# Attention under two MLPs: units in fours, and contexts turned back after the division

### What is the reference?

```python
# q, k, v: (4, 8, 768, 64); mem_k, mem_v: (4, 8, 8, 64)
for c in range(nc):                                   # chunk, left_ctx, right_ctx = 32, 16, 8
    ...
    scores = scale * np.matmul(q_c, k_full.transpose(0, 1, 3, 2))
    scores = scores - np.max(scores, axis=-1, keepdims=True)
    a = np.exp(scores)
    a = a / (np.sum(a, axis=-1, keepdims=True) + 1e-09)
    out[:, :, c_start:c_end] = np.matmul(a, v_full)
...
h = x @ w_in                                          # x: (3072, 512), w_in: (512, 2048)
g = s * np.maximum(h, 0.0) ** 2 + b
x = g @ w_out                                         # w_out: (2048, 512)
h = x @ w2_in
out = (h - np.tanh(h)) @ w2_out
```

### Which lines change?

- Units go four at a time (a quad), three quads a tile: scores in steps 0, 6 and 12, the transposes two steps later, the contexts three, the turn back and the copy out four steps later.
- The transposed exponentials are taken as they are, not normalised, as the weights of the context matmuls, and v is what moves, so the contexts come out with tokens on partitions. VectorE multiplies them by the reciprocal of the sum while taking them out of PSUM, TensorE transposes the result, and ScalarE copies it into the MLP's input.
- There are 9 places for units instead of 6, and the first two quads of a tile are loaded ahead of the store that stood before them.
- The additive mask from DRAM gives way to a constant added to the few scores outside the sequence.
- The stretch ahead of tile 0 is ordered anew, in three quads.

The diff, cut to its core:

```diff
-DUOS = UNITS // 2
+QUAD = 4
+QUADS = UNITS // QUAD
 Q_COLS, K_COLS, V_COLS = CHUNKS * CHUNK, CHUNKS * KEYS, CHUNKS * HDIM
 UNIT_COLS = Q_COLS + K_COLS + V_COLS
 WCOLS = D + D
@@ -36,21 +37,18 @@
 STEPS = M + DOWN_LAG
 G_SLOTS = 4
 P_SLOTS = 2
-QKV_SLOTS = 6
-DUO_SLOTS = QKV_SLOTS // 2
-SETS_FIRST = 3
-TRANSPOSE_LAG_FIRST = 2
...
+QKV_SLOTS = 9
+S_STEPS = {6 * v: v for v in range(QUADS)}
+T_STEPS = {6 * v + 2: v for v in range(QUADS)}
+C_STEPS = {6 * v + 3: v for v in range(QUADS)}
+X_STEPS = {6 * v + 4: v for v in range(QUADS)}
...
+        probs = sbuf("probs", [P, P_SLOTS, QUAD, 2, KEYS])
+        probsT = sbuf("probsT", [P, QUAD, P])
+        mixed = sbuf("mixed", [P, QUAD, 2, HDIM])
...
         def unit_home(A, u):
 
-            if first(A) and u >= QKV_SLOTS:
-                return (*spares, qkv_sb[:, 0], qkv_sb[:, 2], qkv_sb[:, 3])[u - QKV_SLOTS]
-            return qkv_sb[:, u % QKV_SLOTS]
-
-        def duo_load(A, v):
-
-            if first(A) and v >= DUO_SLOTS:
-                return ((spare_loaded[0], 1), (spare_loaded[1], 1), (duo_loaded[1], 2))[v - DUO_SLOTS]
             if first(A):
-                return duo_loaded[v], 1
-            before = (1, 2, 1)[v % DUO_SLOTS]
-            return duo_loaded[v % DUO_SLOTS], 2 * A - 2 + before + v // DUO_SLOTS + 1
+                return (*(qkv_sb[:, n] for n in range(QKV_SLOTS)), *spares)[u]
+            n = QUADS * (A - 1) + u // QUAD
+            return qkv_sb[:, QUAD * (n % 2) + u % QUAD]
+
+        def quad_load(A, v):
+
+            if first(A):
+                return (quad_loaded[0], quad_loaded[1], spare_loaded)[v], 1
+            n = QUADS * (A - 1) + v
+            return quad_loaded[n % 2], n // 2 + 2
 
         def unit_parts(A, u):
             home = unit_home(A, u)
@@ -178,36 +175,30 @@
 
         def attention_banks(A, v):
 
-            if first(A) and v % SETS_FIRST < 2:
-                n = v % SETS_FIRST
-                return acc_ps[:, 2 * n:2 * n + 2]
+            if first(A) and v < 2:
+                return acc_ps[:, 2 * v:2 * v + 2]
             return att_ps[:]
 
         def scores_at(A, v):
-            return attention_banks(A, v)[:, :, 0:2 * KEYS].rearrange("p h (u k) -> p h u k", u=2)
+            return attention_banks(A, v)[:, :, 0:QUAD * KEYS].rearrange("p h (u k) -> p h u k", u=QUAD)
 
         def turned_at(A, v):
-            return attention_banks(A, v)[:, 0, P:3 * P].rearrange("p (u q) -> p u q", u=2)
-
-        def context_at(A, v, hd):
-            rows = slice(hd * HDIM, (hd + 1) * HDIM)
-            return attention_banks(A, v)[rows, hd, P:3 * P]
+            return attention_banks(A, v)[:, :, 2 * P:4 * P].rearrange("p b (u q) -> p b u q", u=2)
+
+        def context_at(A, v):
+            return attention_banks(A, v)[:, :, 0:QUAD * HDIM].rearrange("p h (u d) -> p h u d", u=QUAD)
 
...
-            def load_duo(A, v):
-                loaded, _ = duo_load(A, v)
-                for u in (2 * v, 2 * v + 1):
-                    if first(A):
-                        wait(sp, context_ready, {9: 1, 10: 2}.get(u, 0))
-                    elif u % 2 == 0:
-                        if isinstance(A, int) and A == 1 and v < DUO_SLOTS:
-                            sp.wait_ge(context_ready, (5, 6, 3)[v])
-                        else:
-                            sp.wait_ge(context_ready, DUOS * A + v - DUO_SLOTS + 1)
+            def load_quad(A, v):
+                loaded, _ = quad_load(A, v)
+                if not first(A):
+                    n = QUADS * (A - 1) + v
+                    sp.wait_ge(context_ready, n + 1 if n < 2 else n + 2)
+                for u in range(QUAD * v, QUAD * v + QUAD):
                     sp.dma_start(unit_home(A, u), qkv_in[A, u]).then_inc(loaded, 16)
 
...
-            load_duo(0, 0)
-            load_duo(0, 1)
+            load_quad(0, 0)
             load_w_first(0)
-            load_duo(0, 2)
+            load_quad(0, 1)
             load_w_first(1)
-            for v in range(DUO_SLOTS, DUOS):
-                load_duo(0, v)
-            load_edge(1)
-
-            def attention_loads(A):
-                for v in range(DUOS):
-                    load_duo(A, v)
-
-            attention_loads(1)
-            for T in range(1, TILES - 2):
-                load_edge(T + 1)
-                store_x2(T - 1)
-                attention_loads(T + 1)
-            load_edge(TILES - 1)
-            store_x2(TILES - 3)
-            attention_loads(TILES - 1)
+            load_quad(0, 2)
+            load_quad(1, 0)
+            load_quad(1, 1)
+            for T in range(TILES - 1):
+                if T > 0:
+                    store_x2(T - 1)
+                load_quad(T + 1, 2)
+                if T + 2 < TILES:
+                    load_quad(T + 2, 0)
+                    load_quad(T + 2, 1)
             store_x2(TILES - 2)
...
-            def duo_scores(A, v):
-                loaded, count = duo_load(A, v)
-                pe.wait_ge(loaded, 32 * count)
-                if first(A):
-                    wait(pe, context_copied, v - SETS_FIRST + 1)
-                else:
-                    pe.wait_ge(probs_exp, DUOS * A + v)
-                    pe.wait_ge(context_copied, DUOS * A + max(v - 1, 0))
-                    pe.wait_ge(ident_loaded, 16)
+            def quad_scores(A, v):
+                loaded, count = quad_load(A, v)
+                pe.wait_ge(loaded, 64 * count)
+                if not first(A):
+                    pe.wait_ge(context_copied, QUADS * A + v)
                 sc = scores_at(A, v)
-                for i in range(2):
-                    q, k, _ = unit_parts(A, 2 * v + i)
+                for i in range(QUAD):
+                    q, k, _ = unit_parts(A, QUAD * v + i)
                     for c in range(CHUNKS):
                         for hd in range(2):
                             rows = slice(hd * HDIM, (hd + 1) * HDIM)
@@ -285,30 +261,32 @@
                                            start=True, stop=True)
                 mm.then_inc(scores_ready, 1)
 
-            def duo_transpose(A, v):
-                pe.wait_ge(probs_ready, DUOS * A + v + 1)
-                if not first(A):
-                    pe.wait_ge(context_copied, DUOS * A + v)
-                for i in range(2):
-                    mm = pe.transpose(turned_at(A, v)[:, i],
+            def quad_transpose(A, v):
+                pe.wait_ge(probs_exp, 2 * (QUADS * A + v + 1))
+                for i in range(QUAD):
+                    mm = pe.transpose(turned_at(A, v)[:, i // 2, i % 2],
                                       probs[:, v % P_SLOTS, i].rearrange("p h k -> p (h k)"), ident[:])
                 mm.then_inc(probsT_ready, 1)
 
-            def duo_context(A, v):
-                pe.wait_ge(probsT_copied, DUOS * A + v + 1)
-                if not first(A):
-                    pe.wait_ge(probs_exp, DUOS * A + min(v + 2, DUOS))
-                    pe.wait_ge(ident_loaded, 16)
-                for i in range(2):
-                    _, _, val = unit_parts(A, 2 * v + i)
+            def quad_context(A, v):
+                pe.wait_ge(probsT_copied, QUADS * A + v + 1)
+                at = context_at(A, v)
+                for i in range(QUAD):
+                    _, _, val = unit_parts(A, QUAD * v + i)
                     for c in range(CHUNKS):
                         for hd in range(2):
                             rows = slice(hd * HDIM, (hd + 1) * HDIM)
-                            cols = slice(c * CHUNK, (c + 1) * CHUNK)
-                            at = slice(i * P + c * CHUNK, i * P + (c + 1) * CHUNK)
-                            mm = pe.matmul(context_at(A, v, hd)[:, at], val[rows, c], probsT[rows, v % 2, i, cols],
+                            toks = slice(c * CHUNK, (c + 1) * CHUNK)
+                            mm = pe.matmul(at[toks, hd, i], probsT[rows, i, toks], val[rows, c],
                                            start=True, stop=True)
                 mm.then_inc(context_ready, 1)
+
+            def quad_turn(A, v):
+                pe.wait_ge(context_scaled, QUADS * A + v + 1)
+                for i in range(QUAD):
+                    mm = pe.transpose(turned_at(A, v)[:, i // 2, i % 2],
+                                      mixed[:, i].rearrange("p h d -> p (h d)"), ident[:])
+                mm.then_inc(context_turned, 1)
 
...
-                    if attend and s % 2 == 0 and s // 2 < DUOS:
-                        duo_scores(T + 1, s // 2)
-                    if attend and s % 2 == 0 and 1 <= s // 2 <= DUOS:
-                        duo_transpose(T + 1, s // 2 - 1)
-                    if attend and s % 2 == 1 and 3 <= s <= 2 * DUOS + 1:
-                        duo_context(T + 1, (s - 3) // 2)
+                    if attend and s in S_STEPS:
+                        quad_scores(T + 1, S_STEPS[s])
+                    if attend and s in T_STEPS:
+                        quad_transpose(T + 1, T_STEPS[s])
+                    if attend and s in C_STEPS:
```

(303 more changed lines are left out.)

### Where does the old version spend its time?

One profiled execution on the slowest core, in us unless ns is written; L12 is line 12 of the kernel. 1 busy time (PEld: TensorE's weight loads), 2 busy tenths in 40 slices (PEclk: granted clock), 3 DMA queues, 4 the chain that ended last, 5 costly groups with the idle time before them and its releaser, 6 DMA issues.

```text
span 1241.1 us, 21287 instructions
## 1 busy us (share of the span) xinstructions
PE 1187.1 (96%) x8928; PEld 1104.2 (89%) x8928; DVE 470.5 (38%) x988; ACT 437.0 (35%) x1114; POOL 7.7 (1%) x7
## 2 busy tenths in 40 slices
PE   4999898998998998989999999999999999999998
PEld 3799798998998997989999989989999999999997
DVE  4465442433434434424345623233232323232322
ACT  4454342433433433424335523222222323232322
POOL 0000000000000000000000200000000000000000
PEclk9999899998999999999999999999999999999999
DMA  5441312102103103112033301001010101010000
GB/s 185 151 147 54 114 43 69 65 25 90 65 4 111 44 3 112 46 62 72 23 120 120 134 1 37 15 1 52 1 51 1 52 1 51 1 52 1 26 1 26
DMA packets 25502, 69.06 MB, mean 56 GB/s; under 512 B 2752, under 2 KB 3904, under 8 KB 25408
## 3 DMA queue, kind: packets, MB, share of 16 engines
q1 hardware_dynamic: 20656, 51.85, 12.1%
q10 hardware_dynamic: 4752, 15.86, 3.8%
HBM read 55.12 MB, written 12.58 MB: 55 GB/s over the span
## 4 chain that ended last, share of the span: by engine, by line
PE 94%; DMA 3%; DVE 1%; ACT 1%; SPq 1%; issue 0%; ACTq 0%; DVEq 0%
PE h_ps L317 15%; PE h_ps L319 14%; PE h_ps L318 14%; PE acc_ps L340 8%; PE acc_ps L349 7%; PE acc_ps L350 7%; PE acc_ps L341 7%; PE acc_ps L342 7%; PE acc_ps L348 7%; PE att_ps L309 4%; DMA qkv_sb<-qkv_in 3%; PE att_ps L284 2%; PE att_ps L293 1%; PE acc_ps L309 1%; DVE y L632 0%; SPq L211 0%
## 5 line engine op out<-in xcount | busy, mean ns | idle before, releaser
L317 PE MATMUL h_ps<-x_hi,w_hi 128*128 128x384 f32 x1024 | 350.7, 342 | 3.5 <-DVE w_lo L551 3.5
L319 PE MATMUL h_ps<-x_hi,w_lo 128*128 128x384 f32 x1024 | 348.9, 341 | 0.0
L318 PE MATMUL h_ps<-x_lo,w_hi 128*128 128x384 f32 x1024 | 348.0, 340 | 0.0
L457 ACT ACTIVATE act_tmp<-h_ps 128x384 f32<-128x384 f32 x256 | 125.9, 492 | 506.6 <-PE h_ps L319 506.4
L317 PEld LDWEIGHTS h_ps<-x_hi,w_hi 128*128 128x128 f32 x1024 | 196.6, 192 | 10.4 <-DVE w_lo L551 4.0
L318 PEld LDWEIGHTS h_ps<-x_lo,w_hi 128*128 128x128 f32 x1024 | 196.5, 192 | 4.8
L319 PEld LDWEIGHTS h_ps<-x_hi,w_lo 128*128 128x128 f32 x1024 | 196.0, 191 | 0.0
L610 DVE SCALAR_TENSOR_TENSOR act_tmp<-act_tmp,sb_sb 128x384 f32<-128x384 f32 x128 | 79.2, 619 | 279.0 <-ACT act_tmp L457 279.0
L340 PE MATMUL acc_ps<-g_hi,w_hi 128*128 128x384 f32 x512 | 179.4, 350 | 0.0
L608 DVE TENSOR_TENSOR act_tmp<-h_ps,act_tmp 128x384 f32<-128x384 f32 x128 | 71.3, 557 | 273.4 <-ACT act_tmp L457 273.4
L341 PE MATMUL acc_ps<-g_lo,w_hi 128*128 128x384 f32 x512 | 171.3, 334 | 0.0
(11 more groups left out here) (57 smaller groups left out, 805.0 us busy)
## 6 DMA issues: line engine op xcount, KB each, us to landing
qkv_sb<-qkv_in SPq DMA_DIRECT2D x93, 320.0 KB, 4.0
w_raw<-w_in ACTq DMA_DIRECT2D x28, 512.0 KB, 3.3
x_scratch<-y SPq DMA_DIRECT2D x8, 768.0 KB, 4.3
x_raw<-x_scratch SPq DMA_DIRECT2D x8, 768.0 KB, 5.9
out<-y SPq DMA_DIRECT2D x7, 768.0 KB, 4.2
w_raw<-w_in SPq DMA_DIRECT2D x2, 512.0 KB, 6.7
qkv_sb<-w_in ACTq DMA_DIRECT2D x2, 512.0 KB, 7.0
out<-y SPq DMA_DIRECT2D x3, 256.0 KB, 2.1
```

The costliest lines, as they stand in the source:

```text
L317: pe.matmul(h, wh, x_hi[:, k], start=(i == 0), stop=False, skip_group_check=True)
L318: pe.matmul(h, wh, x_lo[:, k], start=False, stop=False, skip_group_check=True)
L319: mm = pe.matmul(h, wl, x_hi[:, k], start=False, stop=(i == KD - 1), skip_group_check=True)
L457: nc.scalar.activation(act_tmp[:, m % 2], h_ps[:, m % 2, 0:TILE], ACT.Tanh if second(T0) else ACT.Relu).then_inc(act_done, 1)
```

### How long did it take before?

| | |
|---|---|
| median of 3 runs | 1241.57 us (1241.42 to 1242.4) |
| the profiled execution, its own time | 1242.86 us |
| its span | 1241.1 us |
| TensorE (PE) busy | 1187.1 us (96%) |
| VectorE (DVE) busy | 470.5 us (38%) |
| ScalarE (ACT) busy | 437.0 us (35%) |
| mean granted TensorE clock | 0.988 |
| share of the chain that ended last | PE 94%, DMA 3%, DVE 1%, ACT 1% |
| moved by DMA | 69.06 MB, mean 56 GB/s |

### What was predicted before the run?

TensorE was taken to bound the kernel, also where attention is woven into tiles 0 to 6. The terms 30 + 9.5 + 12.6 - 2 gave 50 us less; with perhaps a little more from the contexts, 1190 us, range 1175 to 1203.

### Faster or slower?

Change in run time: -4.2%.

The changed kernel takes 1188.7 us (median of 4 runs, 1187.62 to 1189.67), against 1241.49 us before (1240.12 to 1242.4) on the same chip: a ratio of 0.9575, 95% interval [0.9559, 0.9592], 52.8 us less. The forecast was 1190.

What follows compares the result with a forecast made beforehand.

Steps and rivals of the forecast that it cites:

- The waits: First step of six tiles: TensorE's waits for q, k and v units go with loads ahead of the store, about 30 us.
- The slow matmuls behind each wait: After each of six waits, about eleven matmuls come every 0.32 us instead of 0.17: 1.6 us each, about 9.5 us.
- The contexts and the turn: Attention woven into tiles: contexts gain 1.34 us a quad, turning back costs 0.74; net 12.6 us less over 21 quads.
- The old contexts: Woven attention on TensorE: contexts before the change took 1.05 us for two units.
- The new contexts: Woven attention on TensorE: with the scores' shape, contexts take the scores' 0.38 us for two units.
- The turn back: Woven attention on TensorE: costs as much as the transposes of two units, 0.37 us, twice: 0.74 us a quad.
- the wait for exponentials: In the woven steps: VectorE and ScalarE get no more work than they can hide; nothing was added to the sum.
- a rival: Longer pieces make TensorE wait 2.5 us in each of 21 quads, ending about 1243 us; slower given 0.04.
- The stretch ahead of tile 0: Ahead of tile 0: four units must land before first scores, softmax and contexts go in longer pieces; 2 us more.

### Why the prediction came out within 1.3 us of the time, and what in it was wrong

The main cause of the gain is the order of SyncE's work. With the loads moved ahead of the store, and nothing else changed, the kernel before fell from 1241.2 to 1201.9 us, 39 of the 53 us. With the store put back ahead of the loads, the changed kernel took 1238.4 us: without the order, all the rest is worth 2.8 us, mostly because the six waits become 1.6 us longer each with four units to land. The store waits until the tile before has been drained, all loads issued behind it wait too, and TensorE stood 5.0 us at the start of six tiles. The nine places and the larger pieces are not needed for this.

**The waits: right.** The prediction took 30 us for six waits. When the order alone was changed, TensorE's waits for units ahead of scores in the attention's own banks fell from 32.0 us in seven to 2.2 us in one.

**The slow matmuls behind each wait: right, 1.6 us each.** In the kernel before the granted clock was 1.00 until the engine stopped, and 0.51 in the 4.2 us after the wait: the lower of its two levels, 1.2 GHz against 2.4. Matmuls came every 0.32 us instead of 0.17. With the order alone changed it was 1.00 throughout, and a tile became 6.6 us shorter, 5.0 + 1.6. The Trainium skill gives the clock gate these two levels ("TensorE: Matmul & The Clock Gate", "What's actually happening"); the 0.51 and 1.00 of this trace agree. So a stall costs more than its own length, and about a quarter of this gain (9.5 of 39.3 us) was clock.

**The contexts and the turn: right in direction, too small by almost half.** The prediction had 0.6 us for four units, 12.6 in all. Between the MLP's matmuls the timelines show 2.52 us for the old contexts of four units, 0.98 for the new ones and 0.43 for the turn: 1.11 us, 23.3 in all. All three prices were off:
- The old contexts were priced at the chain's 1.05 us for two units. With the matmul slowed behind them they cost 1.26, which is 0.42 us more for four units.
- The new contexts were priced by the chain's 0.38 us for the scores of two units, 0.76 for four. They cost 0.98, 0.22 us more.
- The turn back was priced at 0.74 us, by doubling the 0.37 us that the chain shows for two transposes. Those two stand right behind scores, and part of the scores' price lay in their row: scores of two units alone cost 0.58 us and not 0.38, with two transposes behind them 0.76, and two transposes alone cost 0.22. Four cost 0.43, and issued a second time 0.46.

Of the 1.11 us, 0.34 come from the larger piece and not from the form: contexts of the old form cost 2.18 us for four units in one piece and 2.52 in two. The prediction gave the larger pieces nothing. Scores and transposes in fours are worth a little more (0.99 + 0.43 us for four units against 2 x 0.76). The times agree: behind the order the change brought another 1201.9 - 1188.7 = 13.2 us, and that holds a new loss of 11.0 us (below), so the rest of it was worth about 24. What the mask made as a constant adds to this was not measured by itself.

With the old form in fours, and the division and the turn left out, the kernel took 1202.7 us, 14.0 more than the changed kernel. So the new form pays for its turn back and more: 2.18 us against 0.98 + 0.43, or 0.77 us for four units.
**What was left out of the sum: the wait for exponentials.** The prediction held that VectorE and ScalarE get no more than they can hide, and named the contrary only as a rival, half a microsecond in each of 21 quads. The size was right (11 us) and the place wrong: it all comes from the first four units of a tile. ScalarE's order in the changed kernel, at that tile's start, shows why:

```profile
202.97 0.32 ACT L416 ACTIVATE probs<-att_ps,neg_max 128x64 f32<-128x64 f32 x1 [0.54 <-DVE neg_max L562]
...
204.14 0.50 ACT L443 ACTIVATE act_tmp<-h_ps 128x384 f32<-128x384 f32 x1
205.33 0.62 ACT L452 ACTIVATE g_hi<-act_tmp,sb_sb 128x384 fp32r<-128x384 f32 x1 [0.69 <-DVE act_tmp L599]
205.85 0.30 ACT L416 ACTIVATE probs<-att_ps,neg_max 128x64 f32<-128x64 f32 x1
...
206.72 0.32 ACT L416 ACTIVATE probs<-att_ps,neg_max 128x64 f32<-128x64 f32 x1
```

The second half of the exponentials stands behind the next step's activation and its answer from VectorE, and ends 6.5 us after the scores began. Steps 0 and 1 of a tile have no down-projection, so only two up-projections, 4.2 us, stand between scores and transposes; the other two groups of four have two down-projections more there, 8.3 us in all, and do not wait. With the transposes of the first four units and what follows them one step later, the kernel took 1177.7 us, 11.0 less.

**The stretch ahead of tile 0: taken too long.** The prediction added 2 us for it. The work woven into tile 0 starts at 45.4 us in the changed kernel. In the kernel before it starts at 46.0 us, and at 44.4 with only later loads moved, so from one execution to another this stretch differs by 1.6 us, and the change made it at most 1.0 us longer.

In all, the gain of the contexts was taken 11 us too small, and the missed wait cost 11 us. That these two cancelled out is luck; it is why the total is so near.

### What carries over to other kernels?

Where one queue issues both stores and loads, look for a store that waits for late work with loads behind it whose places are long free: moving the loads of six units ahead of it was worth 3.2% here. Price a small piece between large matmuls by what it adds between its neighbours, not by its own row or its step in the chain: behind another small piece, part of that one's price can lie in it. Count too what it costs to go to weights of another shape and back. After a stall has been removed, look again at the shortest distance between steps of a woven chain: a step of the pattern that lacks part of the work (here the first two of a tile) gives less cover than all others.

### What did the runs show of the hardware that was not expected?

- Fp32 transposes of 128 x 128 between the MLP's matmuls cost TensorE 0.11 us each, whether two stand together (0.22 us), four (0.43) or eight (0.87), though each one's own row says 0.28 us. Issued 84 times more they made the kernel 9.6 us longer.
- Waits of nearly the same length left different clocks. Behind the wait of 3.1 us in tile 0 of the changed kernel matmuls came every 0.32 us from 52.5 to 55.4 us, at a granted clock of 0.50. Behind one of 3.25 us in tile 0 of the kernel whose first four units come later they came every 0.17 to 0.18 us from the second on, at 1.00. The 1.4 us waits of the later tiles left the pace at 0.17 too.
- The pace and the granted clock do not agree everywhere. Ahead of tile 0 of the changed kernel matmuls came every 0.32 us from 41.8 to 44.7 us, where the profile has a granted clock of 1.00. Why is open.
